# Windowed attention into a gated MLP into routed attention: the last tile's scores in other PSUM banks, and two reorderings beside them

## What was changed

The scores of the last tile (steps 8 and 9, made while TensorE is in step 6) go to banks 3 and 6 instead of 0 and 1, and wait for the biases of step 6, which held that pair before, instead of those of step 7. In batches 1 to 3 ACT rounds tile 2 of x ahead of the rectification of the v of tile 1 instead of behind it. In the first batch, at steps 4 and 6, DVE makes the masked second copy directly behind the first bias of the step, ahead of the reciprocal and the joining of blocks.

```diff
+LAST_BANKS = (3, 6)
@@ ACT, steps of stage 1
                 for m in range(ND1):
-                    if m % 2 == 0 and m >= 2:
+                    if m % 2 == 0 and m >= 2 and (first or m != 6):
                         high_x(m // 2 - 1)
...
                     n = m - first
                     if n % 2 and 3 <= n < ND1 - 1:
+                        if m == 5:
+                            high_x(2)
                         relu_v((n - 3) // 2)
@@ DVE, bias1
-                        scores, table = bank[:, S1_BANKS[g % 2], w * (m % 2):w * (m % 2) + w], bias_last[:, h // 2, :]
+                        scores, table = bank[:, LAST_BANKS[g % 2], w * (m % 2):w * (m % 2) + w], bias_last[:, h // 2, :]
@@ DVE, steps of stage 1
                     elif m < ND1 - 3:
                         bias1(b, 2 * m + 4)
+                        if first:
+                            copy_pt1_second(m)
                         reciprocal1(b, 2 * m + 3)
                         join1(b, 2 * m + 4)
-                        copy_pt1_second(m)
+                        if not first:
+                            copy_pt1_second(m)
                         bias1(b, 2 * m + 5)
@@ TensorE, scores1
-                elif m in (4, 5, 6, 7):
+                elif m in (4, 5, 6, 7, 8):
                     pe.wait_ge(s1_bi, U1 * b + units1(2 * m - (4 if m == 4 else 2))[0][0])
...
-                            to = bank[half, S1_BANKS[j], w * (m % 2):w * (m % 2) + w]
+                            to = bank[half, LAST_BANKS[j], w * (m % 2):w * (m % 2) + w]
```

## What the kernel has to compute

```python
# q, k, v: (4, 8, 576, 64); x after it: (4, 576, 512)
def _attn_ref(q, k, v):                       # stage 1
    scores = scale * np.matmul(q, k.transpose(0, 1, 3, 2))
    bias = slopes[:, None, None] * (-np.abs(rel).astype(np.float32))[None, :, :]
    mask = (rel >= 0) & (rel < 128)
    scores = np.where(mask, scores + bias[None], -1e9)
    attn = softmax(scores)                    # max, exp, sum
    return np.matmul(attn, v)

def _moe_ref(x, w_in, w_spatial, b_spatial, w_out):
    h = np.maximum(x @ w_in, 0.0)
    u, v = h[..., :512], h[..., 512:]
    v_n = (v - mean(v)) / sqrt(var(v) + 1e-6)
    v_s = einsum('ts,bsd->btd', w_spatial, v_n) + b_spatial[None, :, None]
    return (u * v_s) @ w_out

def _moe2_ref(x, w_gate, wq, wk, wv, wo):     # 4 experts, the best 2 of each token
    # causal attention of head size 64 for each expert, out += w_e * (a @ v) @ wo[e]
```

## Baseline

| | |
|---|---|
| median of three runs | 483.76 us (483.64 to 483.89) |
| the profiled execution, its time and its span | 483.2 us, 481.3 us |
| TensorE matmul busy in the span | 471.9 us (98%) |
| DVE, ACT, POOL busy | 317.4 (66%), 273.0 (57%), 201.7 (42%) |
| TensorE busy, 270 to 275 us (third batch, steps 4 and 5) | 5.00 of 5.00 us |
| TensorE busy, 275 to 276 us | 0.55 of 1.00 us |
| TensorE busy, 276 to 292 us (to the end of stage 1 and beyond) | 16.00 of 16.00 us |
| DVE busy, 262 to 276 us | 13.29 of 14.00 us |
| granted TensorE clock | 1.00 in all of these stretches |

### Its profile

How to read it: one execution, slowest core, us unless ns; L and a number is a source line. 1 busy time by engine, 2 the same in 40 slices (tenths; PEclk the granted TensorE clock), 3 DMA queues, 4 the chain that set the end, 5 groups by cost and what they waited for, 6 DMA issues and landing times.

```text
span 481.3 us, 10761 instructions
## 1 busy us (share of the span) xinstructions
PE 471.9 (98%) x3858; PEld 408.3 (85%) x3858; DVE 317.4 (66%) x1247; ACT 273.0 (57%) x827; POOL 201.7 (42%) x373
## 2 busy tenths in 40 slices
PE   8899999999999999999999999999999999999997
PEld 5678998999777789999887789999877779999975
DVE  7986774367878855337778955436777975235783
ACT  7775672346676645245776745334776664335664
POOL 4452615423434428742244426760443433461431
PEclk9999999999999999999999999999999999999999
DMA  7929320004110181002311072002301000000111
GB/s 227 343 71 273 144 87 1 1 1 138 46 34 25 32 231 35 1 1 52 110 35 45 1 198 99 1 1 49 98 36 57 1 0 2 2 1 10 40 46 54
DMA packets 33513, 31.64 MB, mean 66 GB/s; under 512 B 6003, under 2 KB 24435, under 8 KB 33461
## 3 DMA queue, kind: packets, MB, share of 16 engines
q1 hardware_dynamic: 33460, 30.97, 21.0%
HBM read 23.88 MB, written 4.72 MB: 59 GB/s over the span
## 4 chain that ended last, share of the span: by engine, by line
PE 64%; DVE 18%; ACT 11%; issue 5%; DMA 1%; POOL 0%; DVEq 0%; SPq 0%; POOLq 0%; ACTq 0%
PE bank L1441 14%; PE bank L1443 14%; PE bank L1442 14%; ACT p L839 6%; DVE ring L954 4%; PE bank L1428 4%; PE bank L1512 4%; PE bank L1720 3%; PE bank L1698 3%; PE bank L1470 3%; DVE pt L1041 2%; DVE p L1220 2%; DVE ring L965 2%; PE bank L1447 1%; PE bank L1448 1%
## 5 line engine op out<-in xcount | busy, mean ns | idle before, releaser
L540 POOL TENSOR_SCALAR ring<-ring,r 128x128 f32<-128x128 f32 x144 | 58.9, 421 | 80.4 <-DVE r L974 80.1
L626 POOL TENSOR_SCALAR p<-p,r,wgt 128x128 f32<-128x128 f32 (+3 forms) x64 | 38.3, 610 | 95.2 <-DVE wgt_last L1267 50.0
L654 ACT ACTIVATE ring<-ring,neg 128x128 f32<-128x128 f32 x144 | 56.8, 397 | 20.2 <-DVE ring L965 17.9
L839 ACT ACTIVATE p<-p,neg 128x128 f32<-128x128 f32 (+4 forms) x72 | 41.8, 581 | 29.7 <-DVE neg L1220 29.7
L954 DVE CUSTOM_DVE_ANT_0 ring<-bank,bias 128x256 f32<-128x256 f32 (+1 forms) x128 | 43.3, 382 | 1.6 <-PE bank L1428 1.2
L590 POOL TENSOR_TENSOR g_lo<-uT,g_hi 128x288 fp32r<-128x288 f32 x32 | 25.3, 815 | 36.4 <-ACT g_hi L805 20.4
L1441 PE MATMUL bank<-g_hi,w_c_hi 128*128 128x288 f32 x128 | 38.6, 302 | 0.3
L1441 PE MATMUL bank<-x_hi,w_in_hi 128*128 128x288 f32 x128 | 38.2, 298 | 0.0
L1428 PE MATMUL bank<-k,q 64*128 64x256 f32 (+2 forms) x320 | 36.6, 365 | 1.6 <-DVE neg L954 1.3
L1441 PE MATMUL bank<-w_spatial_hi,vn_hi 128*128 128x288 f32 x128 | 37.8, 295 | 0.0
L1443 PE MATMUL bank<-x_hi,w_in_lo 128*128 128x288 f32 x128 | 37.7, 295 | 0.0
(11 more groups left out here) (193 smaller groups left out, 1441.0 us busy)
## 6 DMA issues: line engine op xcount, KB each, us to landing
v_in<-v SPq DMA_DIRECT2D x16, 256.0 KB, 3.7
out<-o_sb SPq DMA_DIRECT2D x16, 256.0 KB, 2.0
q<-qT SPq DMA_DIRECT2D x15, 256.0 KB, 4.1
k<-kT SPq DMA_DIRECT2D x15, 256.0 KB, 5.2
v_minus_v_of_tile_above<-v SPq DMA_DIRECT2D x9, 256.0 KB, 4.4
w_in_raw<-w_in SPq DMA_DIRECT2D x4, 512.0 KB, 5.8
w_cat_raw<-wcat SPq DMA_DIRECT2D x1, 1544.0 KB, 6.7
w_spatial_raw<-wsT SPq DMA_DIRECT2D x1, 1152.0 KB, 7.8
```

What stands on the lines that cost most here:

```text
L540: last = nc.gpsimd.tensor_scalar(p, p, r1[:, i % 2, h:h + 1], 0.0, ALU.mult, ALU.add)
L626: nc.gpsimd.tensor_scalar(p, p, r3[:, i % 2, e:e + 1], by, ALU.mult, ALU.mult).then_inc(s3_sd, 1)
L654: nc.scalar.activation(x, x, ACT.Exp, bias=neg1[:, u % SLOTS1:u % SLOTS1 + 1], scale=-1.0, accum_out=sum1[:, i % 2, h:h + 1]).then_inc(s1_ ...
L839: nc.scalar.activation(p, p, ACT.Exp, bias=neg3[:, w % 4:w % 4 + 1], scale=-1.0, accum_out=sum3[:, i % 2, es[0]:es[0] + 1]).then_inc(s3_ex, 1)
```

## Timing with the edit

New time over old: 0.9973, so close to no change.

| | before | after |
|---|---|---|
| median | 483.77 us (483.0 to 485.21, 12 runs) | 482.4 us (481.7 to 484.35, 12 runs) |
| ratio | | 0.9973, 95% interval 0.9962 to 0.9985 |
| the profiled execution, its time and its span | 483.2 us, 481.3 us | 482.35 us, 480.5 us |

The change takes 1.4 us off, 0.27%. The two profiled executions stand only 0.85 us apart, because that of after lost 0.35 us in its first 9 us, ahead of anything that the change touches.

A forecast was written before the change was run, and what follows sets the result against it. TensorE was taken to set the pace, with the DVE close behind. From 483.76 us, 1.3 us for batches 1 to 3 and 0.1 us for the first batch were subtracted, giving 482.4 us, range 481.9 to 483.0.

The forecast's parts named there:

- 1.3 us gained in batches 1 to 3: Last tile's scores in batches 1 to 3: the stop for banks 0 and 1 goes whole, 3 x 0.44 = 1.3 us.
- 0.1 us in the first batch: First batch, step 4: early masked copy clears most of the values' 0.70 us stop; only about 0.1 us survives.
- these biases to be done about 2 us ahead: Banks 3 and 6: the scores wait for biases done about two microseconds earlier, so the whole stop goes.
- The size of that wait: Last tile's scores, batches 1 to 3: once per batch TensorE stops about 0.44 us, 1.3 us in three stops.
- The order of x: v product, batches 1 to 3: x_lo would cost about 0.1 us; x_hi first starts it an estimated 0.2 us earlier.
- the step that failed: First batch: masked copy rises about 0.67 us, exponential and rectified v slip about 0.65 us; about 0.1 us is gained.
- The way to a slower kernel: ScalarE queues behind x_hi; costing 0.5 us at later transposes per batch gives 485.2 us; slower by over 0.2%: 0.05.

## Afterwards

### Why the prediction of the time held, and which of its steps did not

The forecast was 482.4 us (1.3 us gained in batches 1 to 3, 0.1 us in the first batch), and 482.4 us was measured against 483.77 us. That it came out to the tenth is luck, since two misses cancel: batches 1 to 3 gave more than forecast, and the first batch lost time instead of gaining. Below, the v product is the product of a tile of x with the v half of w_in, and distances are counted between starts of weight loads in one trace, because the start of the kernel varies by up to 0.9 us.

**The main cause: a wait for PSUM banks was on the path in three batches, and it is gone.** The last tile's scores waited for banks 0 and 1, read last by the DVE's biases of the tile before. In the third batch the idle time ahead of their weight loads fell from 0.66 to 0.17 us, and the distance between the v product's first weight loads of steps 5 and 6 from 4.96 to 4.44 us; it fell by the same 0.52 us in the second and the fourth batch. The biases that the scores wait for now had ended 3.1 us before them. (The forecast took these biases to be done about 2 us ahead of the last ones of step 7; in the trace of before it was 3.5 us, 272.30 against 275.76. Nothing in the sum hangs on it.) Counted from step 4 of the first batch to the last matmul, the change without its masked copy was 1.64 us shorter than before, and its median was 481.99 us (ratio 0.9955, 0.9939 to 0.9972). In the third batch TensorE's matmuls stopped for nothing else from there on (16.00 of 16.00 us busy from 275 to 291 us), so the gain was kept. The scores had to wait because those of step 7 still filled both banks and would have been overwritten. The Trainium skill, PSUM — Partial Sum Buffer, section "PSUM bank collisions raise a hardware error", gives a further reason to guard by bank, "The hardware does **not** arbitrate or stall", and asks for a semaphore per bank and quadrant. No run here shows an unguarded write; what the traces show is that another pair of banks makes the same guard free.

**The size of that wait was taken too small.** The forecast used 0.44 us, the idle time ahead of the matmuls (1.3 us in three stops). The starts of the weight loads show 0.49 us, and the distance between v loads 0.52 us, so three batches give 3 x 0.52 = 1.56 us and not 1.3. The Trainium skill, Perfetto Trace Analysis, section "Per-instruction lifecycle: what the profiler-reported window actually captures", says that TensorE's ends in a profile are estimated and not observed; the traces agree, in that an idle time counted from such an end was 0.05 to 0.08 us short of what the starts of instructions show. Starts are the better ruler. The forecast also put nothing for the new banks in the first batch; there the last tile's scores came 0.06 us sooner behind the v load of step 4 (7.38 us without the moved copy, 7.44 us before).

**The order of x: the reasoning held.** The forecast said that x_lo would become the limit once the bank wait was gone, at a cost of about 0.1 us in each batch, and that rounding x ahead of the rectification would clear it. With the banks alone the v load waited 0.20 us for x_lo (distance 4.66 us against 4.44 us, a cost of 0.22 us: TensorE came 0.52 us sooner and not 0.44), and with the order of x alone nothing changed (4.95 us, ratio 1.0001). The new order starts x_lo 0.29 us earlier, counted from the v load of step 5 (3.92 us behind it before, 3.63 us after); 0.2 us had been estimated. So the two parts are worth more together than apart: 0.30 us in a batch for the banks, nothing for the order, 0.52 us for both.

**The first batch: the step that failed.** The forecast looked at step 4 alone. There it said rightly that most of the 0.70 us stop of the values would turn into a wait for the rectified v: a wait of 0.46 us for it appeared. But the distance to the next v load went from 4.34 to 4.39 us instead of falling by the forecast 0.1 us, because the sum put nothing for the hand-over: the matmul started 0.14 us after the rectified v had ended. The larger miss is that the same diff also moves the copy at step 6, and the sum has no term for step 6. There the copy's input is not ready: the DVE stood 0.86 us in front of it with the joining of blocks behind it. Counted from the last tile's scores, the exponential started at 3.96 us where it had started at 2.78, behind it came a rounding of w_in and then the rectified v at 4.87 us where it had been at 3.68, and the v product of step 7 was 0.28 us late (5.57 against 5.29 us). With the masked copy alone moved in the kernel before, the way to the end was 0.31 us longer. With it moved at step 4 only, or with the joining put back ahead of it at step 6, the distance was 5.28 us again, with medians of 481.91 and 481.96 us. So the part that was meant to be worth 0.1 us costs about 0.3 us by the DVE's and ScalarE's fixed orders; without it the change was timed at 481.99 us. That ACT works strictly in order is also said by the Trainium skill, Perfetto Trace Analysis, section "Per-instruction lifecycle: what the profiler-reported window actually captures", and the trace agrees: the product that the rectification reads had ended at 36.06, and it started at 37.44, behind an exponential that still lacked its input.

**The way to a slower kernel** that the forecast named, two exponentials and the rectification held up on ScalarE by x_hi's wait for the values product, did not come about in batches 1 to 3: in the third batch x_hi started at 275.76, right behind the exponential, and the rectified v was there about 0.5 us before the v load at 277.36. It is the same kind of blocking that did come about in the first batch, by another instruction.

**What stays open.** The timed medians can't place the 0.3 us of the first batch by themselves: the intervals of the kernels with and without the masked copy overlap (0.9962 to 0.9985 against 0.9939 to 0.9972), and the copy alone gave 0.9997 with 0 and 0.3 us both inside. It rests on distances within the traces, which repeat to about 0.02 us in the two kernels that have the loss and in all six that haven't. Of the 0.44 us by which the copy lengthens the way to the end in the changed kernel, 0.36 us are there by the v load of step 7 (13.01 against 12.65 us behind that of step 4): 0.05 us from the early copy at step 4 and 0.3 us from that at step 6. The remaining 0.08 us are not placed.

### What to carry to other kernels

Where an engine stops for a buffer and not for data, look first for a buffer that is free already; then ask, shifted by the whole stop, which input comes last, and move that too, because either move alone may be worth little or nothing. An instruction that waits for its input blocks all that stands behind it in its engine's order, so moving one ahead pays only if its input is there at the new place, and each place to which an edit applies has to be read, not only the one with the stop. Gains of a few tenths of a microsecond are read as distances between starts of instructions in one trace; spans and medians carry chance that is as large.

### What the runs showed of the hardware that was not expected

The start of the kernel differs from execution to execution by more than the effects studied here: the v load of step 4 in the first batch stood at 24.78, 25.13, 25.71, 25.47, 25.34, 24.83, 25.16 and 24.85 us in eight profiled executions, 0.93 us apart. Almost all of that arose in the first 9 us, where the kernels don't differ: the transposes that start at 8.62 us in the trace of before start at 8.96 and 9.54 us in those of the change and of the new banks alone. From there on the same stretch repeats closely: the third batch's distance was 4.43, 4.43, 4.44 and 4.44 us in the four kernels that have both the banks and the order of x. TensorE's busy time is no guide to such a change: matmuls were busy 471.9 us before and 472.6 us after, while the kernel got faster, at a granted clock of 1.00 throughout, in line with the Trainium skill, Trainium Kernel Development and Optimization, section "Performance Expectations", which calls matmul busy time a bad metric for how close a kernel is to roofline. The weight loads' busy share, one of the two measures that it names instead, was 85% on both sides here.
